# Moving the key-value normalisation and two loads inside each attention/gating stage of a three-layer kernel

**Profile.** One profiled execution on the slowest core, in us unless ns is written; L12 is line 12 of the kernel. 1 busy time (PEld: TensorE's weight loads), 2 busy tenths in 40 slices (PEclk: granted clock), 3 DMA queues, 4 the chain that ended last, 5 costly groups with the idle time before them and its releaser, 6 DMA issues.

```text
span 914.4 us, 15154 instructions
## 1 busy us (share of the span) xinstructions
PE 895.2 (98%) x6132; PEld 831.3 (91%) x6132; DVE 619.3 (68%) x952; ACT 398.7 (44%) x593; POOL 368.7 (40%) x233
## 2 busy tenths in 40 slices
PE   5999999999999999999999999999999999999998
PEld 5799899999999999999899999999999999998987
DVE  6797948677587585765654897866675666757550
ACT  6653543545445445355154254534343343434331
POOL 5774566364572743736223143232232322232320
PEclk9999999999999999999999999999999999999999
DMA  8636673565554735553421302110202020200001
GB/s 297 209 91 224 193 218 113 145 197 174 156 184 134 209 116 156 164 156 82 160 82 42 115 1 87 38 49 24 87 13 87 24 75 25 76 24 24 24 32 49
DMA packets 60037, 99.59 MB, mean 109 GB/s; under 512 B 6720, under 2 KB 25408, under 8 KB 58304
## 3 DMA queue, kind: packets, MB, share of 16 engines
q1 hardware_dynamic: 55360, 89.20, 31.9%
q10 hardware_dynamic: 4608, 9.44, 2.7%
HBM read 78.46 MB, written 19.11 MB: 107 GB/s over the span
## 4 chain that ended last, share of the span: by engine, by line
PE 84%; DVE 7%; POOL 3%; issue 2%; DMA 2%; ACT 1%; SPq 0%; POOLq 0%; DVEq 0%
PE psum L547 50%; PE psum L539 29%; PE psum L626 2%; PE psum L713 1%; DVE split_arena L1535 1%; PE psum L663 1%; POOL plain_arena L1841 1%; DMA split_arena<-q_rec_dram 1%; DMA x_dram<-plain_arena 1%; DMA plain_arena<-in_q_first 1%; PE psum L585 1%; DVE plain_arena L1472 1%; POOL plain_arena L1823 1%; POOL plain_arena L1884 1%; POOL split_arena L1878 0%
## 5 line engine op out<-in xcount | busy, mean ns | idle before, releaser
L547 PE MATMUL psum<-split_arena 128*128 128x288 f32 x4032 | 556.7, 296 | 3.0 <-DVE split_arena L1535 2.3
L547 PEld LDWEIGHTS psum<-split_arena 128*128 128x128 f32 x4032 | 545.0, 189 | 11.0 <-DVE split_arena L1535 4.0
L539 PE MATMUL psum<-split_arena 128*128 128x512 f32 x1248 | 294.9, 391 | 1.6 <-DVE plain_arena L1549 1.4
L539 PEld LDWEIGHTS psum<-split_arena 128*128 128x128 f32 x1248 | 230.5, 188 | 48.8 <-DVE plain_arena L1549 2.8
L1963 POOL TENSOR_TENSOR plain_arena<-plain_arena 128x576 f32<-128x576 f32 x64 | 107.7, 1683 | 278.7 <-ACT plain_arena L1082 278.7
L1594 DVE SCALAR_TENSOR_TENSOR plain_arena<-plain_arena 128x576 f32<-128x576 f32 x64 | 96.2, 1503 | 2.2
L1589 DVE TENSOR_SCALAR plain_arena<-plain_arena 128x576 f32<-128x576 f32 x64 | 36.0, 563 | 86.9 <-ACT plain_arena L1076 86.9
L1076 ACT ACTIVATE plain_arena<-psum 128x576 f32<-128x576 f32 x64 | 41.6, 651 | 106.1 <-PE psum L547 73.7
L1873 POOL TENSOR_TENSOR plain_arena<-plain_arena 128x2 f32<-128x2 f32 (+1 forms) x24 | 20.4, 852 | 131.8 <-DVE plain_arena L1489 131.8
L1884 POOL TENSOR_TENSOR plain_arena<-plain_arena 128x576 f32<-128x576 f32 x32 | 49.4, 1544 | 51.8 <-DVE plain_arena L1528 51.8
L1082 ACT ACTIVATE plain_arena<-plain_arena 128x576 f32<-128x576 f32 x64 | 43.7, 683 | 42.6 <-DVE split_arena L1767 39.5
(11 more groups left out here) (107 smaller groups left out, 776.6 us busy)
## 6 DMA issues: line engine op xcount, KB each, us to landing
x_dram<-plain_arena ACTq DMA_DIRECT2D x32, 288.0 KB, 2.1
plain_arena<-x_dram SPq DMA_DIRECT2D x8, 1152.0 KB, 6.0
out_rows<-plain_arena SPq DMA_DIRECT2D x36, 256.0 KB, 2.0
plain_arena<-in_kT SPq DMA_DIRECT2D x7, 1152.0 KB, 5.1
plain_arena<-in_k SPq DMA_DIRECT2D x7, 1024.0 KB, 7.3
plain_arena<-in_v SPq DMA_DIRECT2D x28, 256.0 KB, 4.3
plain_arena<-in_q_heads SPq DMA_DIRECT2D x6, 1152.0 KB, 8.6
split_arena<-q_max_dram SPq DMA_DIRECT2D x12, 576.0 KB, 6.4
```

The source lines that it names most:

```text
L539: mm = e.matmul(out, stat[s], mov[m], start=first and n == 0, stop=last and n == 2, skip_group_check=True)
L547: mm = e.matmul(out[:, h, 0:NH], stat[s], mov[m][:, h * NH:(h + 1) * NH], start=first and n == 0, stop=last and n == 2, skip_group_check=True)
```

**Old kernel.**

- median of 3 runs: 916.24 us (915.39 to 918.73)
- profiled execution: 916.24 us, span 914.4 us, granted clock 0.998
- TensorE matmuls (PE): 895.2 us busy, 98%
- VectorE (DVE): 619.3 us busy, 68%
- ScalarE (ACT): 398.7 us busy, 44%
- GpSimd (POOL): 368.7 us busy, 40%

**Reference program.**

```python
# attention, per head (64 columns)
q_s = exp(q - max(q, -1)); q_s = q_s / (sum(q_s, -1) + 1e-9)
k_s = exp(k - max(k, 2));  k_s = k_s / (sum(k_s, 2) + 1e-9)     # over the 576 rows
attn = q_s @ (k_s.T @ v)                                        # "bhsd,bhde->bhse"
x = attn laid out as (8, 576, 512)
# gated layer
h = gelu(x @ w_in)                       # 512 -> 1024
u, v = h[..., :512], h[..., 512:]
v_n = (v - mean(v)) / sqrt(var(v) + 1e-6) * g_ln
v_s = einsum("ts,bsd->btd", w_sg, v_n) + b_sg[None, :, None]
x = x + (u * v_s) @ w_out                # 512 -> 512
# convolution layer
h = relu(x @ w_in2)                      # 512 -> 1024
gate = sigmoid(conv3(h, conv_w))         # depthwise, over rows
out = (h * gate) @ w_out2                # 1024 -> 512
```

**Modification.** In the stages of batches 1 to 6 (and, where no next batch exists, 7) VectorE and ScalarE do the same instructions in another order. VectorE: the two query subtractions 0 and 1 follow `affine(1)`, 2 and 3 follow `affine(2)`; `lo_g(2)` now comes ahead of `affine(3)`; `finish_kv` and `lo_kv` come after `affine(3)` and ahead of `lo_g(3)`. ScalarE: `hi_kv` comes just ahead of `hi_g(3)`. On the transfer queue, the load of the queries of batch `n` comes right after the store of the query reciprocals, and the spread of the key maxima ahead of two `v` loads. The first stage keeps its compute order.

```diff
--- before.py
+++ after.py
@@ -463,19 +463,19 @@
                         load_kT(n)
                     store_q_max(m + 1)
                     store_q_rec(m + 1)
+                    if n is not None:
+                        load_q(n)
                     spread_q_max(m + 1)
                     if n is not None:
                         store_kmax(n)
                     load_q_rows(m + 1)
+                    if n is not None:
+                        spread_kmax(n)
                     load_v(m + 1, 2)
                     load_v(m + 1, 3)
                     move_tail(m)
-                    if n is not None:
-                        spread_kmax(n)
                     spread_q_rec(m + 1, 0)
                     spread_q_rec(m + 1, 1)
-                    if n is not None:
-                        load_q(n)
                 if n is not None:
                     load_v(n, 0)
                     load_v(n, 1)
@@ -1207,14 +1207,10 @@
                             tile(3)
                         elif f == 3:
                             tile(4)
-                    elif a is not None and f == 1:
-                        hi_q_rows(a, 0)
-                        hi_q_rows(a, 1)
-                        hi_kv(a)
-                    elif a is not None and f == 2:
-                        hi_q_rows(a, 2)
-                        hi_q_rows(a, 3)
-                    if start and f == FT - 1:
+                    elif a is not None and f in (1, 2):
+                        hi_q_rows(a, 2 * f - 2)
+                        hi_q_rows(a, 2 * f - 1)
+                    if a is not None and f == FT - 1:
                         hi_kv(a)
                     if a is None and f == FT - 1:
                         hi_x2(0)
@@ -1704,32 +1700,20 @@
                 else:
                     if a is None:
                         lo_w2(3)
-                    affine(m, 0)
-                    lo_g(m, 0)
-                    affine(m, 1)
-                    if a is not None:
-                        finish_kv(a)
-                        lo_q_rows(a, 0)
-                    lo_g(m, 1)
-                    affine(m, 2)
-                    if a is not None:
-                        lo_kv(a)
-                    affine(m, 3)
-                    if a is not None:
-                        lo_q_rows(a, 1)
-                    lo_g(m, 2)
-                    if a is not None:
-                        lo_q_rows(a, 2)
-                    else:
-                        lo_w2(W2_LATE)
-                        lo_x2(0)
-                    lo_g(m, 3)
-                    if a is not None:
-                        lo_q_rows(a, 3)
-                if start:
+                    for f in range(FT):
+                        if f > 0:
+                            lo_g(m, f - 1)
+                        affine(m, f)
+                        if f in (1, 2) and a is not None:
+                            lo_q_rows(a, 2 * f - 2)
+                            lo_q_rows(a, 2 * f - 1)
+                if a is not None:
                     finish_kv(a)
                     lo_kv(a)
-                    lo_g(m, FT - 1)
+                else:
+                    lo_w2(W2_LATE)
+                    lo_x2(0)
+                lo_g(m, FT - 1)
                 if start:
                     max_k(n, 0)
                     max_k(n, 1)
```

**Effect.** Slower: a run takes 0.64% more time than it did.

The changed kernel took 922.81 us (median, 921.4 to 923.4) against 916.39 us: a ratio of 1.0064, with a 95% interval of 1.005 to 1.008. It is 6.4 us slower. The profiled execution has a span of 921.9 us at a granted clock of 0.996, against 914.4 us at 0.998.

What follows compares the result with a forecast made beforehand. TensorE was taken to bound the changed stages; 0.4 to 0.9 us more wait per stage gave plus 2.4 to 5.4 us over six, a little less if the longest wait shrank: 919.0 us expected, range 915.5 to 921.5.

Steps and rivals of the forecast that it cites:

- The stretch and the sign: Mix units of six stages: TensorE's subtraction wait, 2.3 us in all, is all the reorder can remove; net slower expected.
- The price of the swap: Subtraction for f = 2 before the fourth affine: wait of 0.6 to 0.7 us replaces 0.29, plus 0.4 per stage.
- The size of the whole: Over six stages, the later fourth affine costs 2.4 to 5.4 us in all.
- the worse case: Two query subtractions beside the 1.43 us gate slow it by half a microsecond: plus 0.9 us per stage.
- That the key-value work could be late: Key-value work, 0.86 us of it, moves behind the affine; the last subtraction has about three microseconds before its first use.
- the early query load would be neutral: Earlier query load takes bandwidth while vectors wait 6.20 us for GpSimd, not for the load: no cost expected.
- The prediction's other remark: Longest subtraction wait at the mix units, 0.9 us, may shrink because the query load no longer follows the reciprocals.

**Why the prediction was wrong: right place, too small a price, and a queue that was not neutral.**

The main cause of the 6.4 us is that VectorE starts the affine of the last mix unit 2.2 us later in each middle stage (batches 2 to 6), so TensorE, which reads its result in the output product, waits 1.51 us instead of 0.29: the affine now stands behind a subtraction whose input comes through GpSimd and ScalarE, and the pairs of query subtractions make that chain a microsecond longer. Over the five middle stages that is 6.1 us. With the engines' order changed alone and all transfers as before, the kernel was 5.6 us slower and showed 1.5 us in four of these stages and 1.7 in one.

**The stretch and the sign were right.** The prediction said that TensorE bounds these stages, that its wait of 0.29 us at the mix units is all there is to win, and that putting the subtraction of f = 2 ahead of the last affine costs more than it saves. The subtraction cannot start before a chain of gate, rounding and hand-over is done, and the affine, whose input is ready earlier, now stands behind it.

**The price of the swap was right.** The prediction put the new wait at 0.6 to 0.7 us. With only that swap made to the old kernel, each middle stage but one waited 0.6 us, and the other 0.7. (The kernel as a whole was 4.4 us slower, since waits in batches 1 and 6 grew as well.)

**The size of the whole was too small: this is the step that failed.** The prediction added at most 0.5 us for query subtractions that run beside the gate, and gave that only as the worse case. So its price was 0.4 us per stage, 0.9 at worst, where 1.2 was measured. There are two pairs, and both work. The first pair makes the gate beside it 1.95 us instead of 1.44, and the third affine starts 0.5 us later for it. The second pair makes the next gate 1.94 us instead of 1.43. The rounding then starts 1.02 us later, and the wait is 1.51 us, not 0.6. With the whole change but the last affine ahead of the subtraction again, the wait was 0.62 us; with the swap and no pair, 0.61. Each alone adds 0.33 or less, and both together add 1.2, because the affine then stands behind the chain which the pairs have lengthened.

**Why the pair lengthens the gate.** What counts is which starts first. Both pairs start 0.6 us ahead of the gate, and the gate grows by half a microsecond. In the old kernel one query subtraction stood beside the first gate too, but started 0.33 us after it: it took 1.72 us itself and the gate kept 1.44. In its batch 1, where a subtraction had started 0.6 us ahead of the gate (131.67 and 132.26), the gate took 1.95. With the key-value work put back in front of them, the pairs started after the gates, and the gates took 1.44 and 1.43. The two query subtractions took 3.15 us as a pair, while one alone, with GpSimd idle, took 0.75; the gate took 0.52 us longer. The second of the pair shows 1.77 us, from 379.26 to 381.03, and the gate beside it ends at 380.41: from there to its end are 0.62 us, about one undisturbed subtraction. So it looks as if whichever starts first holds the other off until it ends. The Trainium skill, page "SBUF — State Buffer", section "SBUF: two separate sides", says that VectorE instructions with two inputs from SBUF and GpSimd instructions that read SBUF take turns on a port pair, the one that starts first having it for the whole instruction: it is "an **exclusive lock**, not a bandwidth split"; the 0.52 us that the gate gains and the 0.62 us behind its end agree with it, and so does the gate of 1.44 us that had started first. No run here moved the pair to where GpSimd is idle while the rest of the change stayed.

**That the key-value work could be late was right.** The last subtraction came in time for its first use in every stage. With that work put back to its old place and the rest of the change kept, the kernel took 931.3 us, since 1 us of VectorE work then stood in front of the first pair and 0.9 us in front of the second, and each stage waited 2.5 us.

**That the early query load would be neutral was wrong in one stage.** The prediction read a middle stage, where the vectors wait for GpSimd and not for the load. In batch 1 the 2 KB store of the key maxima took 13.9 us to land instead of 6.2, right behind the load and the spread of the maxima of the queries. The spread of the key maxima waits for that store, and with the change it stands ahead of the tail copy, so the copy went out 2.3 us later; it then took 5.6 us to land instead of 2.2, and TensorE waited 2.6 us for it. With both transfers moved and the engines as before, the wait was 2.4 us; with the load alone moved, it was gone, though the copy still took 5.1 us. So the wait needs both, the late issue and the slow landing. Issued at 121.04 but landing in 2.2 us, the copy would have been there at 123.2 (an estimate), and TensorE came to it at 124.15. The late issue comes from the moved spread, the slow landing goes with the traffic of the moved load. This is read from one profile of each order; the times of the two, 3.2 and 1.9 us above the kernel before, also contain stretches at a granted clock of 0.50, which came behind waits in some executions and not in others. The Trainium skill, page "DMA: Bandwidth & Descriptors", section "Queues, rings and completion order", says that each DMA engine consumes the descriptors of a queue in the order of its ring; this small store that took 13.9 us behind a 1.15 MB load agrees with it. The prediction's other remark was that the longest wait, 0.9 us in batch 1, shrinks when the query load no longer follows the reciprocals. It did shrink, to 0.6 us with the whole change and 0.3 with both transfers moved, but not for that reason: with the query load alone moved it stayed at 0.9. It shrinks where the tail copy has already held TensorE up for 2.4 to 2.6 us, so that the reciprocals are in time. Of the whole loss the transfers are the small part: 6.4 us with them, 5.6 without.

**A gain that it did not see.** In batch 6 the old kernel lost 1.4 us because a store of x1, the stage's output rows, took 5.8 us to land: VectorE's next addition waited for it, and TensorE for that. The prediction held the waits at the mix units for all that the reorder could remove. The weight loads of the next part, which wait for the last query subtraction, had been issued at 443.35, 4.8 us before the first store. With the change that subtraction ends earlier against the output product, the loads go out 10.0 us before the store (447.97 and 457.98), and the wait is gone. When only the swap was made, the loads went out 4.2 us before the first store, and TensorE waited 3.0 us there. That the collision depends on this distance is read from the traces; no run changed the distance alone, and with the transfers alone moved it was 4.8 us as before and the wait 2.0.

The sum for the whole change: 6.1 for the middle stages, 2.3 for batch 1 (2.6 and 0.6 instead of 0.9), less 1.4 for batch 6, is 7.0 us of waits, against 7.5 in the spans and 6.4 in the medians. The matmuls at the lower clock in batch 1 add 1.6 to the waits of that one profiled execution, so the spans agree with the sum only to about a microsecond.

**What to carry to other kernels.**

Before an instruction that a busy engine is waiting for, put only work whose input is ready: here the affine could start when the mix unit was done, and standing behind a chain over two other engines cost it 0.3 us per stage, and 1.2 us once work beside that chain slowed it. When two reorderings each look cheap, price them together, along the chain: they add to more than their sum when one lengthens what the other waits for. In an in-order transfer queue look at what a moved entry waits for, not only at its bytes: a spread that waits for a 2 KB store held up a copy that was due. And a wait that shrinks may have moved: look at what held the engine up before it.

**What the runs showed of the hardware.**

A 128x576 query subtraction on VectorE took 0.75 us with GpSimd idle and up to 1.99 us beside a GpSimd product (1.77 with the whole change). The product grew from 1.43 to 1.95 us where the subtraction had started first, and kept 1.44 where it started second. A VectorE affine of the same size that reads PSUM took 0.72 to 0.82 us in every run. A 2 KB store took 6.2 us to land behind 1.15 MB of spreads and 13.9 us with another 1.15 MB load ahead of them. The store of x1 near the end of batch 6 took from 2.1 to 6.9 us to land, over 5 us only where the weight loads had been issued 4 to 5 us ahead of the first store. After waits of 1.8 to 2.6 us TensorE's granted clock stood at 0.50 for about 3 us in some profiles, which cost 28 matmuls 1.6 us, and stayed at 1.00 in others, once after 3.0 us.
